# First head's shift row made on chip, proj ahead of q, shift rows sent ahead of head 1's parts: an attention and mixture-of-experts kernel

## Chip, cores and metric

One core of a Trainium2 chip. The metric is the device time of one execution in microseconds (us), the median of several runs. TensorE (PE) multiplies matrices out of SBUF into PSUM; VectorE (DVE), ScalarE (ACT) and GpSimd (POOL) work on elements; SyncE (SP) here only issues DMAs. ACT issues DMAs too. Each of these has its own in-order stream of instructions, and they wait for each other by semaphores.

## What is computed

```python
def _attn_ref(q, k, v, proj):                    # q, k, v: (2, 8, 768, 64), proj: (64, 6)
    q_bucket = sum((q @ proj > 0) * 2 ** arange(6)); k_bucket = the same of k
    scores = where(q_bucket == k_bucket, q @ k.T / sqrt(64), -1e9)
    scores = scores - max(scores)                # row by row
    attn = exp(scores); attn = attn / (sum(attn) + 1e-9)
    return attn @ v
x = attn_out as (1536, 512)
x = (silu(x @ moe_w_in)) @ moe_w_out             # 512 -> 2048 -> 512
out = top-1 mixture of 8 experts on x (512 -> 1024 -> 512), rows with x @ w_skip <= 0 passed through
```

The change touches the attention alone, and mostly its first microseconds.

## The kernel before

**Heads and pairs.** The 16 heads are worked in 8 pairs (`PAIRS`), head a = 0 or 1 of a pair. A pair has 12 steps: step s handles head s // 6 and one block of 128 keys. A step's scores are four matmuls (L672 features, L675 masks and shift), ACT takes their exponential twice (L987, L989), POOL subtracts the rounded one (L1532), and two steps later PE multiplies by the values with six matmuls (L693). Numbers in float32 are split into a high and a low float32r part so that PE can take them at full rate.

**Preparing a head.** Before a pair's scores come 37 items, in a fixed order: four T items (transpose of raw q and k, halves h = 0 and 1, L639; ACT rounds them into `hi_rows`, L975; DVE makes `lo_rows`, L1201), four J items (projection on `proj`, L643 to L645; DVE turns signs into mask rows 64 to 75 of `q_mask` and `k_mask`, L1214), 12 M items per head (scores with the mask, for the row maxima only, L654; DVE reduces each to a maximum per row, L1217) and one MT item per head (the six columns of maxima, L1225, transposed by PE, L658, floored and negated by DVE into `shift_rows`, L1220). SP then lays the shift row into row 76 (`SHIFT_ROW`) of the head's `q_lm` (`lay_shift`, L403 to L407). The scores of a head wait for its parts, its mask rows and its shift row (L664 to L666): `score_in`, `mask_in`, `shift_in`.

**Order by hand.** In the steady state the next pair's items are interleaved with this pair's matmuls (`STEP_ITEMS`, `PLACES`), and M items share the two banks of `work_ps`, so an M item waits until DVE has reduced the one two before it (L624). Pair 0 has nothing to hide behind: its T, J, head-0 M and MT items run ahead (`AHEAD`, L741 to L748), on six PSUM banks, with dummy matmuls (`stay_busy`, L733) in between; its head-1 items are spread over steps 0 to 3 (`FIRST_TODO`), three of them at place 0 of step 0, that is ahead of the first scores (L704). ACT's program for pair 0 takes each T item's rounding and then copies it into `q_mask` or `k_mask` (L1034 to L1040), then issues DMAs for head 1's features, the query masks, the key masks and, after two value casts, head 1's parts (L1041 to L1047).

**SP's queue.** SP issues one DMA after the other, each after its wait. At the start: q and k of pair 0 (four DMAs), v, the five parts of head 0 (`spread_parts`), the shift row, then q and k of pair 1 (L457 to L461). In each pair `attention_loads` (L432 to L450) issues, in this order: the last shift row of this pair, the next pair's features, the gathering of this pair's predecessor's sums, query masks, key masks, the storing of the inverse sums, the parts of head 0, the spreading of the inverse (`rden`, L422), the parts of head 1, q and k of the pair after the next (`load_qk`, L376), and the shift row of the next pair's head 0.

**Who waits for rden.** DVE's `normalise` (L1247 to L1254) of the pair before runs at steps 9 and 10, between the M reductions of those steps; it waits for both `rden` DMAs.

```python
for idx in range(AHEAD):
    if idx == FIRST_AT[_J[0]]:
        pe.wait_ge(proj_ready, 1)
    if idx == FIRST_AT[_M[0]]:
        stay_busy(24)
    if idx >= FIRST_AT[_M[6]]:
        stay_busy(5)
    prep(0, 0, idx)
stay_busy(24)
```

Of the kernel before, what the change touches and what calls it, by code (L numbers as in the profile page):

```python
# [15 lines left out]
P = 128  # L16
# [44 lines left out]
C_ID, C_UP, C_MASK = 0, P, 2 * P  # L61
C_I8 = C_MASK + 4
# [24 lines left out]
FIRST_ITEMS = _T + _J + _M[:2 * KT] + _MT[0:1] + _M[2 * KT:] + _MT[1:2]  # L87
# [31 lines left out]
def constants():  # L119
# [20 lines left out]
def build(nc, q, k, v, proj, moe_w_in, moe_w_out, moe2_w_skip, moe2_w_gate, moe2_w1, moe2_w2, const, out):  # L140
    with ExitStack() as whole:
# [139 lines left out]
        spare_ready, own_features = sem("spare_ready"), sem("own_features")  # L281
        raw_in_in = [sem(f"raw_in_in{s}") for s in (0, 1)]
# [40 lines left out]

        q_t = q.rearrange("b h (p j) d -> p (b h) (j d)", p=P)
# [21 lines left out]

        def features_to(queue, u, a):
            part_to(queue, q_mask[a], 0, hi_rows, 0, a, feature_in[a])
            part_to(queue, k_mask[u][a], 0, hi_rows, 1, a, feature_in[a])
# [8 lines left out]
        def query_masks_to(queue, u):  # L358
            for row, dst, signal in ((MROW, q_lm[u][0], mask_in[0]), (MROW2, q_lm[u][1], mask_in[1]),
                                     (MROW2, q_mask[1], masks_apart)):  # L360
# [11 lines left out]
        def _(sp):  # L372
            def load_qk(head, s=(qk_in, qk_in)):
                for raw, rows, signal in ((raw_q, q_t, s[0]), (raw_k, k_t, s[1])):
                    for a in (0, 1):
                        sp.dma_start(raw[:, :, a, :], rows[:, bass.ds(head + a, 1), :].rearrange("p o (j d) -> p (o j) d", d=D)).then_inc(signal, 16)  # L376
# [55 lines left out]
            def attention_loads(p, u, next_hp, after_hp, first=False):  # L432
# [184 lines left out]
        def _(pe):  # L617
            def prep(p, u, idx):
# [8 lines left out]
                if turns > 2 and kind == "M" and (x, h) == (0, 0):  # L627
                    pe.wait_ge(work_free, at(p, "J", 0, "k", 1) + 1)
                cols = slice(h * HALF, (h + 1) * HALF)
# [16 lines left out]
                elif kind == "M":  # L646
                    if x == 0 and h == 0:
# [4 lines left out]
                        if a == 1:  # L652
                            pe.wait_ge(masks_apart, 32 * p + 32)
                    last = pe.matmul(bank[:, 0:HALF], q_mask[a][0:SHIFT_ROW, x * P:(x + 1) * P],  # L654
                                     k_mask[u][a][0:SHIFT_ROW, cols], start=True, stop=True)
                else:
# [4 lines left out]
            def scores(p, u, s):  # L661
# [77 lines left out]
            stay_busy(36)  # L739
            pe.wait_ge(const_in, 16)  # L740
            for idx in range(AHEAD):  # L741
                if idx == FIRST_AT[_J[0]]:
# [222 lines left out]
        def _(act):  # L965
# [76 lines left out]
            act.wait_ge(work_free, at(0, "J", 0, "q", 1) + 1)  # L1042
            query_masks_to(act, 0)
            act.wait_ge(work_free, at(0, "J", 0, "k", 1) + 1)
            key_masks_to(act, 0)
            split_values(0, 0)
# [123 lines left out]
        def _(dve):  # L1170

            made = [0]

# [7 lines left out]
            link(dve.memset(proj_f[:], 0.0), proj_chain, made)  # L1181
            dve.wait_ge(proj_in, 32)
            for head, row in enumerate((MROW, MROW2)):
                dims = slice(head * D, (head + 1) * D)
                for j, of_query in enumerate((True, False)):
                    for r in (0, 1):
                        sign = 1.0 if (r == 0) == of_query else -1.0
                        dst = proj_f[dims, j, row + r * BITS:row + (r + 1) * BITS]
                        link(dve.tensor_scalar(dst, proj2[dims, :], sign, None, ALU.mult), proj_chain, made)
            link(dve.tensor_copy(proj_hi[:], proj_f[:]), proj_chain, made)  # L1190
            dve.tensor_tensor(proj_lo[:], proj_f[:], proj_hi[:].bitcast(F32), ALU.subtract).then_inc(proj_ready, 1)

            def item(p, u, idx):
# [22 lines left out]
                elif kind == "M":  # L1216
                    dve.tensor_reduce(half_max[a][:, x, h:h + 1], ps, AX.X, ALU.max).then_inc(work_free, 1)  # L1217
                else:
# [3 lines left out]
            def maxima(p, a):  # L1222

                dve.wait_ge(work_free, NI * p + at(p, "M", a, KT - 1, 1) + 1)
                dve.tensor_reduce(row_max[a][:], half_max[a][:], AX.X, ALU.max).then_inc(max_ready, 1)  # L1225

# [55 lines left out]
            for idx in range(AHEAD):  # L1282
                item(0, 0, idx)
                if item_of(0, idx)[0] == "M" and item_of(0, idx)[2:] == (KT - 1, 1):
                    maxima(0, 0)
# [108 lines left out]
            for c in range(NCH):  # L1394
# [17 lines left out]
                if c == 0:  # L1412
                    dve.tensor_copy(upper_bf[:], cst[:, C_UP:C_UP + P]).then_inc(tri_ready, 1)
# [82 lines left out]
        def _(pool):  # L1496

            for s, count in ((exp_done, 2), (probs_ready, 2), (probs_used, RING), (x_ready, 2),
                             (shift_in[0], 16), (shift_in[1], 16), (feature_in[0], 32),
# [8 lines left out]

            for u in (0, 1):
# [155 lines left out]
```

## Time and profile before

| | us |
|---|---|
| median of 3 runs (lowest to highest) | 657.51 (656.73 to 658.26) |
| the profiled execution's own time | 656.23 |
| its span in the trace | 654.3 |
| PE busy | 634.8 (97%) |
| DVE, ACT, POOL busy | 387.4, 371.4, 368.2 |
| first scores of pair 0 start | 23.9 |
| first scores of pair 1 start | 57.7 |

Times in the rows below are microseconds from the span's start. PE's busy time is that of pipelined matmuls; the chain of waits is followed back from the end, so a line in it stands for the instruction that set the time there. "SPq" and "ACTq" are DMA issues on those engines' streams, with the time that the issue took. Landing is counted from the issue.

### The profile page before, as it was taken

What the parts mean: (1) busy time and instruction counts of PE and PEld (TensorE: products, weight loads), DVE (VectorE), ACT (ScalarE), POOL (GpSimd) and SP (SyncE); (2) the same over time, 40 slices, a digit from 0 to 9 for tenths busy, and PEclk for the clock granted to TensorE, in tenths of its full rate; (3) what the DMA queues carried; (4) which work ended last, traced back from release to release, by engine and by line L of the source; (5) the groups of instructions that cost most, each with busy time, mean ns of one, the idle gap of its engine ahead of it and who ended that gap; (6) DMA issues with size and microseconds to landing.
All of it is one profiled execution on the core that took longest, in us unless ns stands there. A gap on an engine that the chain in (4) does not pass through costs nothing.

```text
span 654.3 us, 11181 instructions
## 1 busy us (share of the span) xinstructions
PE 634.8 (97%) x3479; PEld 564.5 (86%) x3479; DVE 387.4 (59%) x728; ACT 371.4 (57%) x574; POOL 368.2 (56%) x259
## 2 busy tenths in 40 slices
PE   8799999999999999999999999999999989999996
PEld 7689999999999989788888888888878878999995
DVE  6677777686867776443335777337776354654452
ACT  3466777777777779544445665446656352434440
POOL 2467898898989874265555444554444643222321
PEclk9899999999999999999999999999999989999999
DMA  7767788795959653254354544464445566999700
GB/s 166 149 131 160 164 190 171 159 196 138 231 128 221 144 140 90 56 161 128 112 141 149 160 128 160 128 224 130 145 132 173 159 248 221 403 401 347 252 31 25
DMA packets 97981, 111.17 MB, mean 170 GB/s; under 512 B 36867, under 2 KB 63715, under 8 KB 97952
## 3 DMA queue, kind: packets, MB, share of 16 engines
q1 hardware_dynamic: 95390, 105.94, 58.3%
q10 hardware_dynamic: 962, 1.78, 1.3%
q0 software_dynamic: 1600, 3.10, 1.2%
q8 instruction: 14, 0.23, 0.1%
q14 instruction: 15, 0.12, 0.0%
HBM read 76.57 MB, written 13.45 MB: 138 GB/s over the span
## 4 chain that ended last, share of the span: by engine, by line
PE 56%; issue 20%; POOL 12%; DVE 4%; DMA 3%; ACT 2%; SPq 1%; POOLq 1%; DVEq 0%; ACTq 0%
PE value_ps L693 12%; PE bank L891 9%; POOL wo_lo L1565 7%; PE bank L903 7%; PE work_ps L654 5%; PE bank L763 5%; PE score_ps L672 4%; POOL wi_lo L1561 4%; PE score_ps L675 4%; DVE half_max L1217 2%; DMA q_lm<-shift_rows 1%; PE work_ps L639 1%; PE bank L772 1%; PE bank L774 1%; PE bank L773 1%
## 5 line engine op out<-in xcount | busy, mean ns | idle before, releaser
L1532 POOL TENSOR_TENSOR probs_lo<-probs,probs_hi 128x772 fp32r<-128x772 f32 x84 | 159.5, 1902 | 39.3 <-ACT probs L989 39.2
L1565 POOL TENSOR_TENSOR wo_lo<-raw_rows,wo_hi 128x512 fp32r<-128x512 f32 x48 | 62.0, 1293 | 91.2 <-ACT wo_hi L1057 91.2
L1217 DVE TENSOR_REDUCE half_max<-work_ps 128x1 f32<-128x384 f32 x184 | 98.5, 553 | 23.7 <-PE work_ps L654 18.6
L987 ACT ACTIVATE probs_hi<-score_ps 128x768 fp32r<-128x768 f32 x96 | 78.4, 816 | 54.2 <-PE score_ps L675 53.5
L1561 POOL TENSOR_TENSOR wi_lo<-raw_rows,wi_hi 128x512 fp32r<-128x512 f32 x48 | 70.5, 1469 | 42.4 <-ACT wi_hi L1010 40.2
L1311 DVE TENSOR_TENSOR gf<-bank,sig 128x512 f32<-128x512 f32 x48 | 33.2, 691 | 100.8 <-ACT sig L1069 100.7
L1069 ACT ACTIVATE sig<-bank 128x512 f32<-128x512 f32 x48 | 28.7, 598 | 105.7 <-PE bank L763 105.6
L989 ACT ACTIVATE probs<-score_ps 128x768 f32<-128x768 f32 x96 | 77.8, 811 | 0.0
L772 PE MATMUL bank<-wo_hi,g_hi 128*128 128x512 f32 x188 | 73.1, 389 | 0.0
L773 PE MATMUL bank<-wo_lo,g_hi 128*128 128x512 f32 x188 | 73.1, 389 | 0.0
L774 PE MATMUL bank<-wo_hi,g_lo 128*128 128x512 f32 x188 | 73.1, 389 | 0.0
L693 PE MATMUL value_ps<-probs_hi,v_hi 128*128 128x386 f32 x192 | 66.8, 348 | 3.3 <-DVE probs_lo L1231 1.4
L654 PE MATMUL work_ps<-k_mask,q_mask 76*128 76x384 f32 x184 | 64.7, 354 | 1.7 <-DVE half_max L1217 1.0
L693 PE MATMUL value_ps<-probs_lo,v_hi 128*128 128x386 f32 x192 | 66.3, 345 | 0.0
L693 PE MATMUL value_ps<-probs_hi,v_lo 128*128 128x386 f32 x192 | 65.2, 340 | 0.0
L1317 DVE TENSOR_TENSOR g_lo<-gf,g_hi 128x512 fp32r<-128x512 f32 x48 | 48.7, 1014 | 22.1 <-ACT g_hi L1075 20.6
L675 PE MATMUL score_ps<-q_lm,k_mask 77*128 77x384 f32 x192 | 54.4, 341 | 0.0
L672 PE MATMUL score_ps<-q_hh,k_hl 128*128 128x384 f32 x192 | 51.0, 342 | 1.1 <-DMA q_lm<-shift_rows 1.0
L763 PE MATMUL bank<-xt_hi,wi_hi 128*128 128x512 f32 x192 | 51.6, 390 | 0.2 <-POOL wi_lo L1561 0.2
L763 PE MATMUL bank<-xt_lo,wi_hi 128*128 128x512 f32 x192 | 51.4, 389 | 0.0
L763 PE MATMUL bank<-xt_hi,wi_lo 128*128 128x512 f32 x192 | 51.3, 389 | 0.0
L1430 DVE TENSOR_TENSOR w_lo<-w_raw,w_hi 128x1024 fp32r<-128x1024 f32 x24 | 35.8, 1521 | 24.0 <-ACT w_hi L1129 20.8
(178 smaller groups left out, 1290.3 us busy)
## 6 DMA issues: line engine op xcount, KB each, us to landing
w_raw<-in_moe_w SPq DMA_DIRECT2D x8, 2048.0 KB, 11.2
raw_rows<-in_moe_w_in SPq DMA_DIRECT2D x48, 256.0 KB, 2.8
raw_rows<-in_moe_w_out SPq DMA_DIRECT2D x48, 256.0 KB, 2.7
w_raw<-in_moe_w SPq DMA_DIRECT2D x16, 512.0 KB, 3.5
w_more<-in_moe_w SPq DMA_DIRECT2D x4, 2048.0 KB, 10.6
q_hh<-hi_rows SPq DMA_DIRECT2D x30, 192.0 KB, 3.6
expert_rows<-pad_rows SPq DMA_DIRECT2D x19, 257.0 KB, 4.5
raw_q<-in_q SPq DMA_DIRECT2D x16, 192.0 KB, 4.2
```

What stands on the lines that cost most here:

```text
L654: last = pe.matmul(bank[:, 0:HALF], q_mask[a][0:SHIFT_ROW, x * P:(x + 1) * P], k_mask[u][a][0:SHIFT_ROW, cols], start=True, stop=True)
L675: last = pe.matmul(o[h], k_mask[u][a][0:SHIFT_ROW + 1, keys], q_lm[u][a][0:SHIFT_ROW + 1, cols[h]], start=False, stop=True)
L693: last = pe.matmul(value_ps[:, h, 0:HALF + 2], w[u][:, s, :], e[:, h, :], start=(j == 0 and k_ == 0), stop=(j == KT - 1 and k_ == 2))
L763: last = pe.matmul(h_ps[s][:], w[:, s, d, :], x[:, d, tok], start=(k_ == 0), stop=(k_ == 3 * DT - 1))
L772: pe.matmul(acc_ps[t][:], g_hi[:, s, rows], wo_hi[:, s, :], start=f_is_first, stop=False)
L773: pe.matmul(acc_ps[t][:], g_hi[:, s, rows], wo_lo[:, s, :], start=False, stop=False)
L774: last = pe.matmul(acc_ps[t][:], g_lo[:, s, rows], wo_hi[:, s, :], start=False, stop=f_is_last)
L987: act.activation(probs_hi[s % RING][:, :, 0:HALF], score_ps[s % 2][:, :, 0:HALF], ACT.Exp, scale=float(D) ** -0.5)
L1217: dve.tensor_reduce(half_max[a][:, x, h:h + 1], ps, AX.X, ALU.max).then_inc(work_free, 1)
L1532: pool.tensor_tensor(probs_lo[s % RING][:], probs[s % 2][:], probs_hi[s % RING][:].bitcast(F32), ALU.subtract).then_inc(probs_ready, 1)
L1561: pool.tensor_tensor(wi_lo[:, s], raw_in[:, s], wi_hi[:, s].bitcast(F32), ALU.subtract).then_inc(wi_ready, 1)
L1565: pool.tensor_tensor(wo_lo[:, s, :], raw_out[:, s, :], wo_hi[:, s, :].bitcast(F32), ALU.subtract).then_inc(wo_ready, 1)
```

## The change

Head 0 of pair 0 gets its shift row another way. DVE reduces two banks at once (`own_maxima`, one reduction of 128 x 768 per 128 queries, over both halves of the keys) and writes the result as column 76 of a 77-column tile of zeros (`spread_max`, in the memory of `xf`). PE copies the mask rows of `q_mask` into two banks of `value_ps` by a float32 matmul with the identity (`own_masks`), and adds each block of maxima as row 76 by a matmul of `spread_max` with the identity (`own_shift_row`). DVE then writes rows 64 to 76 of `q_lm[0][0]` in two operations of 13 x 384 (`own_shift`): no transpose of maxima, no shift DMA and no mask DMA for that head. Besides: `proj` arrives by one DMA, first in ACT's queue, ahead of a smaller part of the constants; the eight operations that lay it out wait only at their ends; the J items go q0, k0, k1, q1; the second half of k is loaded from ACT's queue; ACT rounds all four T items before it copies them; dummy matmuls are fewer; head 1's three M items of step 0 go behind the first scores; and in every pair SP issues `load_qk` ahead of the storing of the inverse, and the shift row of head 0 ahead of head 1's parts.

```diff
-C_ID, C_UP, C_MASK = 0, P, 2 * P
+C_ID, C_MASK, C_SHIFT = 0, P, P + 4
+C_EARLY = P + 6
...
-FIRST_ITEMS = _T + _J + _M[:2 * KT] + _MT[0:1] + _M[2 * KT:] + _MT[1:2]
+FIRST_ITEMS = _T + [_J[0], _J[2], _J[3], _J[1]] + _M[:2 * KT] + _MT[0:1] + _M[2 * KT:] + _MT[1:2]
...
+    c[:, C_SHIFT + 1] = 1.0
+    c[SHIFT_ROW, C_SHIFT:C_SHIFT + 2] = FLOOR, -1.0
...
                 spread_key_masks(p + 1, 1 - u)
+                if after_hp is not None:
+                    load_qk(pair_heads(after_hp, u))
                 if not first:
                     store_inverse(p - 1)
                 spread_parts(p + 1, 1 - u, 0)
                 if not first:
                     spread_inverse(p - 1)
+                lay_shift(p + 1, 1 - u, 0)
                 spread_parts(p + 1, 1 - u, 1)
-                if after_hp is not None:
-                    load_qk(pair_heads(after_hp, u))
-                lay_shift(p + 1, 1 - u, 0)
...
-            load_qk(0, first_in)
+            head_to(sp, raw_q, q_t, 0, 0, first_in[0])
+            head_to(sp, raw_q, q_t, 1, 1, first_in[0])
+            head_to(sp, raw_k, k_t, 0, 0, first_in[1])
             load_v(0)
-            spread_parts(0, 0, 0)
-            lay_shift(0, 0, 0)
+            sp.dma_start(cst[:, C_EARLY:C_N], const[:, C_EARLY:C_N]).then_inc(rest_in, 16)
+            sp.wait_ge(hi_ready, NTI)
+            for dst, below, j in ((q_hh[0][0], 0, 0), (q_hh[0][0], 1, 0), (k_hl[0][0], 0, 1)):
+                part_to(sp, dst, below, hi_rows, j, 0, score_in[0])
+            sp.wait_ge(work_free, NTI)
+            part_to(sp, q_lm[0][0], 0, lo_rows, 0, 0, score_in[0])
+            part_to(sp, k_hl[0][0], 1, lo_rows, 1, 0, score_in[0])
             load_qk(pair_heads(0, 1))
...
+            def own_masks(side):
+                pe.matmul(value_ps[0:SHIFT_ROW + 1, side, 0:HALF], ident[0:SHIFT_ROW, 0:SHIFT_ROW + 1],
+                          q_mask[0][0:SHIFT_ROW, side * HALF:(side + 1) * HALF].bitcast(F32), start=True, stop=False)
+            def own_shift_row(i):
+                side, j = divmod(i, KT // 2)
+                pe.wait_ge(work_free, FIRST_AT[("M", 0, i, 1)] + 1)
+                last = pe.matmul(value_ps[0:SHIFT_ROW + 1, side, j * P:(j + 1) * P], spread_max[:, i, :], ident,
+                                 start=False, stop=(j == KT // 2 - 1))
...
+                if isinstance(p, int) and (p, s) == (0, 0):
+                    pe.wait_ge(own_shift, 2)
                 for h in (0, 1):
                     last = pe.matmul(o[h], k_mask[u][a][0:SHIFT_ROW + 1, keys],
...
-                        places = [10 * i // len(todo) if s else 0 for i in range(len(todo))]
+                        places = [10 * i // len(todo) if s else 4 + 2 * i for i in range(len(todo))]
...
-            stay_busy(36)
+            stay_busy(32)
...
+                if kind == "J":
+                    stay_busy(4)
                 if idx == FIRST_AT[_M[0]]:
-                    stay_busy(24)
-                if idx >= FIRST_AT[_M[6]]:
-                    stay_busy(5)
+                    stay_busy(6)
+                if kind == "M" and h == 0 and x == KT // 2:
+                    own_masks(0)
+                    pe.wait_ge(work_free, FIRST_AT[_J[1]] + 1)
+                    own_masks(1)
                 prep(0, 0, idx)
-            stay_busy(24)
+                if kind == "M" and h == 1 and x >= KT // 2:
+                    own_shift_row(x - KT // 2)
...
-            act.dma_start(cst[:], const).then_inc(const_in, 16)
-            act.dma_start(proj2[0:D, :], proj).then_inc(proj_in, 16)
-            act.dma_start(proj2[D:P, :], proj).then_inc(proj_in, 16)
+            act.dma_start(proj2[:], proj.unsqueeze(0).to_broadcast([2, D, BITS])).then_inc(proj_in, 16)
+            act.dma_start(cst[:, 0:C_EARLY], const[:, 0:C_EARLY]).then_inc(const_in, 16)
+            head_to(act, raw_k, k_t, 1, 1, first_in[1])
             for idx in range(NTI):
                 split_high(0, idx)
+            for idx in range(NTI):
...
+                elif isinstance(p, int) and (p, a) == (0, 0):
+                    rows = slice(MROW, SHIFT_ROW + 1)
+                    for side in (0, 1):
...
+                        dve.tensor_scalar(q_lm[0][0][rows, side * HALF:(side + 1) * HALF], value_ps[rows, side, 0:HALF],
+                                          cst[rows, C_SHIFT:C_SHIFT + 1], cst[rows, C_SHIFT + 1:C_SHIFT + 2],
+                                          ALU.max, ALU.mult).then_inc(own_shift, 1)
...
+            def own_maxima(i):
+                idx = FIRST_AT[("M", 0, i, 0)]
+                both = (score_ps[0], score_ps[1], work_ps)[i % 3][:, :, 0:HALF]
...
+                dve.wait_ge(work_full, idx + 2)
+                dve.tensor_reduce(spread_max[:, i, SHIFT_ROW:SHIFT_ROW + 1], both, AX.XY, ALU.max).then_inc(work_free, 2)
```

## Rows read from the trace of the kernel before

**Rows 1.** The page, busy time by engine.
```profile
PE 634.8 (97%) x3479; PEld 564.5 (86%) x3479; DVE 387.4 (59%) x728; ACT 371.4 (57%) x574; POOL 368.2 (56%) x259
```

**Rows 2.** Windows by stage: length, busy us of PE, PEld, DVE, ACT, POOL; granted clock; DMA.
```profile
24.00:57.00 33.00, 30.46 (x168) 27.61 (x167) 24.91 (x49) 21.50 (x32) 22.21 (x13) 1.00 0.69 150
...
150.00:200.00 50.00, 49.93 (x288) 48.24 (x285) 36.12 (x71) 39.37 (x63) 43.41 (x27) 1.00 0.75 164
```

**Rows 3.** The chain that ended last, first 80 us: start, us, what.
```profile
10.53 1.29 DVE q_mask L1214 x2
...
13.57 5.67 DVE half_max L1217 x12
...
19.96 2.56 PE value_ps L736 x24
...
54.16 3.44 DMA q_lm<-shift_rows
```

**Rows 4.** Timeline of all engines, first 31 us: start, us, engine, line, operation.
```profile
0.97 4.02 PE L736 MATMUL value_ps<-spare 128*128 128x128 bf16 x36 [0.97 <-DVE spare L1180]
...
5.77 1.51 PE L639 MATMUL work_ps<-cst,raw_q 128*128 128x128 f32 x6 [0.78 <-DMA raw_q<-in_q]
...
7.41 1.54 PE L639 MATMUL score_ps<-cst,raw_k 128*128 128x128 f32 x6
...
9.44 0.47 ACT L975 CAST hi_rows<-score_ps 128x384 fp32r<-128x384 f32 x1
...
9.62 0.19 PEld L643 LDWEIGHTS score_ps<-hi_rows,proj_hi 128*128 128x128 f32 x1
...
10.14 0.19 PEld L643 LDWEIGHTS work_ps<-hi_rows,proj_hi 128*128 128x128 f32 x1
...
10.52 1.20 SPq L344 DMA_DIRECT2D q_hh<-hi_rows  x2
...
11.36 1.51 PE L736 MATMUL value_ps<-spare 128*128 128x128 bf16 x24
...
13.30 1.12 SPq L344 DMA_DIRECT2D k_hl<-lo_rows  x1
...
24.37 0.51 PE L675 MATMUL score_ps<-q_lm,k_mask 77*128 77x384 f32 x2
...
24.92 0.81 ACT L987 ACTIVATE probs_hi<-score_ps 128x768 fp32r<-128x768 f32 x1 [7.82 <-PE score_ps L675]
```

**Rows 5.** Groups by line and shape, PE, whole span: count, busy us, mean ns.
```profile
L932 PE MATMUL bank<-ht_x,y 128*128 128x128 f32 x32 | 5.6, 356 | 0.0
```

**Rows 6.** DMA issues, first 30 us: out<-in, queue, count, KB each, median us to landing.
```profile
k_hl<-lo_rows SPq DMA_DIRECT2D x1, 192.0 KB, 6.6
```

**Rows 7.** Windows around the first scores, columns as in rows 2.
```profile
17.90:19.50 1.60, 0.00 (x0) 0.00 (x0) 1.50 (x4) 0.00 (x0) 0.81 (x1) 1.00 0.98 177
19.50:22.55 3.05, 2.97 (x26) 2.94 (x27) 0.28 (x1) 0.00 (x0) 0.00 (x0) 0.50 1.00 210
```

**Rows 8.** PE's waits, whole span: total us, times, longest.
```profile
PE score_ps L672 <- DMA q_lm<-shift_rows: 1.0, 3, 0.7
```

**Rows 9.** Timeline of SP's queue in pair 3.
```profile
130.64 0.99 SPq L417 DMA_DIRECT2D inverse_rows<-inverse  x2
...
135.42 1.76 SPq L422 DMA_DIRECT2D rden<-inverse_rows  x2
...
141.43 1.76 SPq L376 DMA_DIRECT2D raw_q<-in_q  x2
143.29 1.37 SPq L376 DMA_DIRECT2D raw_k<-in_k  x2
```

**Rows 10.** Timeline of DVE and PE in pair 3, steps 8 and 9.
```profile
143.26 1.06 DVE L1253 SCALAR_TENSOR_TENSOR xf<-un,rden 128x384 f32<-128x384 f32 x1
...
144.84 0.44 PE L654 MATMUL work_ps<-k_mask,q_mask 76*128 76x384 f32 x1
```

**Rows 11.** The tile rden: its DMAs over the whole span.
```profile
DMA to landing us min/median/max: 3.2/4.2/4.4
```

More of the change, by code:

```diff
@@ L58 @@
 NOWHERE = 1 << 20
-C_ID, C_UP, C_MASK = 0, P, 2 * P
-C_I8 = C_MASK + 4
+C_ID, C_MASK, C_SHIFT = 0, P, P + 4
+C_EARLY = P + 6
+C_UP = C_EARLY
+C_I8 = C_UP + P
 C_LT = C_I8 + E
@@ L345, in part_to, with head_to @@
                             part[a * D:(a + 1) * D, j, :].bitcast(F32)).then_inc(signal, 16)
+        def head_to(queue, raw, rows, head, a, signal):
+            queue.dma_start(raw[:, :, a, :], rows[:, bass.ds(head, 1), :].rearrange("p o (j d) -> p (o j) d", d=D)).then_inc(signal, 16)
         def features_to(queue, u, a):
@@ L356, in parts_to, with query_masks_to @@
             part_to(queue, k_hl[u][a], 1, lo_rows, 1, a, score_in[a])
-        def query_masks_to(queue, u):
+        def query_masks_to(queue, u, first=False):
             for row, dst, signal in ((MROW, q_lm[u][0], mask_in[0]), (MROW2, q_lm[u][1], mask_in[1]),
-                                     (MROW2, q_mask[1], masks_apart)):
+                                     (MROW2, q_mask[1], masks_apart))[int(first):]:
                 queue.dma_start(dst[MROW:SHIFT_ROW, :].bitcast(F32),
@@ L372, in _, with load_qk @@
         def _(sp):
-            def load_qk(head, s=(qk_in, qk_in)):
-                for raw, rows, signal in ((raw_q, q_t, s[0]), (raw_k, k_t, s[1])):
+            def load_qk(head):
+                for raw, rows in ((raw_q, q_t), (raw_k, k_t)):
                     for a in (0, 1):
-                        sp.dma_start(raw[:, :, a, :], rows[:, bass.ds(head + a, 1), :].rearrange("p o (j d) -> p (o j) d", d=D)).then_inc(signal, 16)
+                        head_to(sp, raw, rows, head + a, a, qk_in)
             def load_v(head):
@@ L617, in _ @@
         def _(pe):
+            def own_masks(side):
[6 more added lines that the diff above has]
+                                 start=False, stop=(j == KT // 2 - 1))
+                if i == KT // 2 - 1:
+                    last.then_inc(shift_full, 1)
+                return last
             def prep(p, u, idx):
@@ L628, in prep @@
                     pe.wait_ge(work_free, at(p, "J", 0, "k", 1) + 1)
+                if turns > 2 and kind == "M" and (x, h) == (KT // 2, 0):
+                    pe.wait_ge(work_free, at(p, "J", 0, "q", 1) + 1)
                 cols = slice(h * HALF, (h + 1) * HALF)
@@ L655, in prep @@
                                      k_mask[u][a][0:SHIFT_ROW, cols], start=True, stop=True)
+                elif isinstance(p, int) and (p, a) == (0, 0):
+                    for i in range(KT // 2, KT):
+                        last = own_shift_row(i)
                 else:
@@ L1041, in _ @@
             features_to(act, 0, 1)
-            act.wait_ge(work_free, at(0, "J", 0, "q", 1) + 1)
-            query_masks_to(act, 0)
             act.wait_ge(work_free, at(0, "J", 0, "k", 1) + 1)
             key_masks_to(act, 0)
+            act.wait_ge(work_free, at(0, "J", 0, "q", 1) + 1)
+            query_masks_to(act, 0, first=True)
             split_values(0, 0)
@@ L1170, in _ @@
         def _(dve):
-            made = [0]
             def link(ins, s, count):
@@ L1180, in _ @@
             dve.memset(spare[:], 0.0).then_inc(spare_ready, 1)
-            link(dve.memset(proj_f[:], 0.0), proj_chain, made)
-            dve.wait_ge(proj_in, 32)
+            dve.memset(proj_f[:], 0.0).then_inc(proj_chain, 1)
+            dve.wait_ge(proj_chain, 1)
+            dve.wait_ge(proj_in, 16)
             for head, row in enumerate((MROW, MROW2)):
@@ L1217, in item @@
                     dve.tensor_reduce(half_max[a][:, x, h:h + 1], ps, AX.X, ALU.max).then_inc(work_free, 1)
+                elif isinstance(p, int) and (p, a) == (0, 0):
+                    rows = slice(MROW, SHIFT_ROW + 1)
+                    for side in (0, 1):
+                        if side == 0:
+                            dve.wait_ge(shift_full, 1)
+                        else:
+                            dve.wait_ge(work_full, idx + 1)
+                        dve.tensor_scalar(q_lm[0][0][rows, side * HALF:(side + 1) * HALF], value_ps[rows, side, 0:HALF],
+                                          cst[rows, C_SHIFT:C_SHIFT + 1], cst[rows, C_SHIFT + 1:C_SHIFT + 2],
+                                          ALU.max, ALU.mult).then_inc(own_shift, 1)
+                    dve.wait_ge(own_shift, 2)
+                    dve.sem_inc(work_free, 1)
                 else:
@@ L1281, in _ @@
             dve.wait_ge(const_in, 16)
-            for idx in range(AHEAD):
+            for idx in range(FIRST_AT[_M[0]]):
                 item(0, 0, idx)
-                if item_of(0, idx)[0] == "M" and item_of(0, idx)[2:] == (KT - 1, 1):
-                    maxima(0, 0)
+            for i in range(KT):
+                own_maxima(i)
+            item(0, 0, FIRST_AT[_MT[0]])
             pair(0, 0, first=True)
@@ L1412, in _ @@
                 if c == 0:
+                    dve.wait_ge(rest_in, 16)
                     dve.tensor_copy(upper_bf[:], cst[:, C_UP:C_UP + P]).then_inc(tri_ready, 1)
@@ L1507, in apart @@
                 pool.sem_inc(pool_waits, 1)
+            pool.memset(spread_max, 0.0).then_inc(spread_ready, 1)
             for u in (0, 1):
```

13 lines of the change are left out of this document (10 added, 3 removed).

## Prediction

> **What bounds the kernel now.** The page first: PE is busy for 97% of the span [rows 1], so only stretches in which PE does not work, or works on dummies, can give time back. The windows by stage say where those are. In a steady stretch of attention PE is busy 49.93 of 50 us, in pair 0 it is 30.46 of 33 [rows 2], and before 24 us it is mostly dummies and preparation. The chain of waits says what sets the first scores: DVE's masks, twelve reductions of 5.67 us in all, then PE's 24 dummies, and at the next pair's start the landing of a shift row, 3.44 us after its issue at 54.16 [rows 3]. The timeline gives the single steps [rows 4].
>
> So the change can win in three places: until the reductions start, in them, and behind them. It can win a little at the pair borders, and it can lose wherever SP's new order makes something else late.
>
> **Until the reductions start.** The q transposes wait for raw_q until 5.77 [rows 4]; the bytes ahead of it stay about the same (fewer constants, half of k instead), so I leave this, with 0.5 us either way as bound. The k transposes began at 7.41, the q ones end at 7.28: 0.1 at most from the second queue for k. ACT's last rounding started at 9.44, 0.5 after the transposes ended at 8.95, because a copy for the masks stood in front; without it, it starts near 8.9. Then the four J items: PE's weight loads show one each 0.52 us (9.62, 10.14), and four dummies at 0.063 (24 in 1.51) add 0.25 to each [rows 4]. From about 8.9 that makes 4 x 0.77, to 12.0. DVE's four mask operations of 0.65 (two in 1.29 [rows 3]) follow a J item each, the last ending near 12.6. The first two M items lie beside that last mask, so the reductions start near 12.7, not 13.57: **-0.85**. Bounds: 0, if the dummies and J items run at the rate of the first dummies (36 in 4.02, 0.112 each [rows 4]), and -1.4, if the q load lands 0.5 earlier. Laying out proj is off the path as soon as its DMA goes first: it ends before lo_rows of q. The J order matters because M items of the first half of the queries need only q0, k0 and k1.
>
> **The reductions.** Twelve of 384 columns take 5.67, 0.47 each [rows 3]. No row shows 768 columns out of two banks on DVE. Upper bound: twice 0.47, 0.945. Lower: ACT takes 0.47 for 384 columns and 0.81 for 768 [rows 4], 1.72 times, which makes 0.81. I take the middle, 0.88, six of them 5.28: **-0.4** (0 to -0.8). The Trainium skill's page VectorE: DVE Perf Modes (The TRN2 errata) gives an operation out of PSUM 120 cycles plus one per column at 0.96 GHz; by it one reduction of 768 would take 0.925 and the six 5.55, an estimate, a gain of 0.1. But by it 384 columns take 0.525, and back to back the trace has 0.47, so I stay with the rows.
>
> Beside them PE makes the new matmuls. Float32 of 128 columns costs 5.6 / 32 = 0.175 [rows 5]; the two mask copies of 384 columns so 0.53 each, 1.05 together, beside three reductions of 2.6 us. The last three M pairs still come in time. If that cover goes because PE is at its lower rate, 2.1 us, the fourth reduction is late by up to 1.2.
>
> **Behind the reductions.** Before, from the end at 19.24 to the first mask-and-shift matmul at 24.37 [rows 3, 4] went 5.13 us: row maxima, transpose, floor, a shift DMA, and in its shadow 24 dummies and three M items. Now: the last shift matmul hides beside the first of two 13 x 384 operations. Nearest row: the 44-row q mask, 1.29 for two [rows 3]; with 0.25 for the semaphores 1.55. **-3.6** (bounds -3.9 and -3.2). The feature matmuls of the scores run earlier, in the wait, if head 0's parts are there. Their last DMA was issued at 13.30 and took 6.6 [rows 4, 6], so 19.9. Its chain starts with hi_ready, first issue at 10.52, now near 9.3: landing near 18.6, and the shift needs 19.5. It fits by less than a microsecond.
>
> The first mask-and-shift matmul so moves from 24.37 to 19.5, **-4.85**. Two things take some back. Head 1's three M items now follow the first scores, and with two banks the third waits for a reduction, ahead of step 1's scores. The exponentials, which ran without a gap, get one: **+0.5** (0 to 1.3, three reductions less their overlap). And the clock: PE had nothing to do from 17.9 to 19.5, and from 19.5 to 22.55 its granted clock was 0.50, that is 1.2 GHz [rows 7]. That stretch held dummies, 24 in 2.56 [rows 3], and cost nothing. Now PE is idle for most of 16 to 19, without dummies, and what a low stretch would hold is scores and M items: 14 matmuls of 0.18 in two steps, 2.5 us more if all of them ran at half rate. Part hides behind waits for DVE: **+0.9** (0 to 2.5).
>
> **Shift rows ahead.** PE's waits for a shift row at a pair's start come to 1.0 us in three places [rows 8]. It was sent behind four loads, after 144.66 in pair 3 [rows 9], at 54.16 for pair 1 [rows 3]; now it goes ahead of them, some 3 us earlier: **-1.0** (bound 0, if the exponentials are next in line).
>
> **load_qk ahead of the inverse.** This is the price. In pair 3 the inverse is stored from 130.64, the two rden issues start at 135.42 and about 136.3, the second lands 4.2 later [rows 9, 11], at 140.5, and normalise starts at 143.26 [rows 10]: 2.75 to spare. The four loads take 1.76 + 1.37 and two gaps, 3.3 [rows 9]. Store, parts and rden all move back by that, so normalise would wait 0.55. Queued behind it on DVE are the M reductions of steps 9 and 10, and PE's M item at 144.84 had already just waited for one of them (0.44 instead of 0.34) [rows 10]: what DVE loses, PE loses. Bounds: landing 3.2 after the issue [rows 11], no wait; landing 4.4 and issues that take 3.7, 1.1. An emptier queue should issue faster, so I take 0.28. Five pairs (1 to 5) both load and normalise: **+1.4** (0 to 5.5).
>
> The data of those loads is the other half. The Trainium skill's page DMA: Bandwidth & Descriptors (Two DMAs through the same engine are not ordered) says that within one queue of a DMA engine descriptors start in order. By that rule rden's data stand behind the loads' four times 192 KB too, and what counts is the time to move them, not to issue them; no row here shows rden behind such a load.
>
> **Sum.** -4.85 + 0.5 + 0.9 - 1.0 + 1.4 = -3.05. The profiled execution took 656.23, so 653.2; the median of the runs lies 1.28 higher, so the forecast is **654.5**. The measurement of this kernel can tell about 0.2%, 1.3 us, from no change.
>
> **Rivals.**
> *The inverse becomes the wait* (slower). What counts is not SP's issue but the transfer: four loads of 192 KB, 0.79 MB, take 3.7 to 4.4 us at the 210 and 177 GB/s that the full DMA engines moved [rows 7]. Against 2.75 to spare that is 0.95 to 1.65 per pair, 4.8 to 8.3 in five; with the other terms, -4.45, a time of 657.9 to 661.4, near 658.9 for 1.15 per pair. It outweighs the gain from 0.89 per pair. For it: the reductions at steps 9 and 10 leave DVE no room. Against: data and issue overlap, the parts' issue of 3.5 us runs while the loads move. 0.12. The rule of the Trainium skill's page DMA: Bandwidth & Descriptors, told above, would have it so.
> *No late inverse, clock up* (faster). rden lands in 3.2 and PE stays at 2.4 GHz: -5.35, 652.2. For it: the low stretch came behind 1.6 us without a single matmul [rows 7], and now shift matmuls stand in between. Against: they fill little of that time. 0.2.
> *Head 0's parts land last.* Loads of pair 1 now share the queues from 13 us on; if the last part still lands at 19.9, scores start 0.9 later: 655.4. 0.15.
> *The copies starve DVE*: PE at half rate through the M items, +1.2: 655.7. 0.08.
> That the change does nothing is not a case: the shift DMA is gone from pair 0.
>
> **Numbers.** The forecast case has 0.45 (own range 653.0 to 656.2). Range 651.6, the fast rival with some of the lower bounds, to 657.6, the forecast with 0.9 lost per pair. Faster by over 0.2%: the fast rival and most of the forecast and of the two late cases, 0.77; slower: most of the inverse rival, 0.10; within: the rest, 0.13.
>
> **What would show it.** Reductions starting at 12.7 with 0.88 each; first mask-and-shift matmul near 19.5; a granted clock of 0.50 over the first scores; no wait for a shift row at a pair's start; DVE's normalise waiting for rden by some tenths in pairs 1 to 5. The forecast is wrong if that wait is near 1 us, or if the scores wait for a part's DMA past 20.4.

## The result, and the profile after

The changed kernel takes **665.38 us** (median of 15 runs, 659.32 to 666.46) against 657.51 for the kernel before on the same chip: ratio **1.010**, 95% interval 1.0084 to 1.0116. It is slower, where 654.5 was forecast. The profiled execution took 665.46, its span is 663.6, 9.3 us longer than that of before. The medians lie 7.9 apart: the profiled execution of before, 656.23, was 1.3 below its median, and "The head and the clock" below shows where it gained that.

**The head.** The timeline of the first 23 us answers to [rows 4] (start, us, engine, line, operation; in brackets the idle time before and what ended it):

```profile
0.73 1.46 ACTq L1077 DMA_DIRECT2D proj<-in_proj  x1
...
2.23 0.38 ACTq L1078 DMA_DIRECT2D cst<-in_const  x1
2.64 0.64 ACTq L356 DMA_DIRECT2D raw_k<-in_k  x1
...
6.08 0.88 PE L674 MATMUL work_ps<-cst,raw_q 128*128 128x128 f32 x6 [1.51 <-DMA cst<-in_const]
...
8.72 1.54 PE L674 MATMUL score_ps<-cst,raw_k 128*128 128x128 f32 x6 [1.77 <-DMA raw_k<-in_k]
...
10.45 0.67 PE L678 MATMUL score_ps<-hi_rows,proj_hi 128*128 128x384 f32 x1
...
15.12 1.82 DVE L1294 TENSOR_REDUCE xf<-score_ps 128x1 f32<-128x768 f32 x2 [0.16 <-PE score_ps L689]
...
20.46 0.44 PE L645 MATMUL value_ps<-cst,xf 128*77 128x128 f32 x2 [0.42 <-DVE xf L1294]
...
20.94 1.27 DVE L1273 TENSOR_SCALAR q_lm<-value_ps,cst 13x384 fp32r<-13x384 f32 x2 [0.54 <-PE value_ps L645]
...
22.26 1.01 PE L715 MATMUL score_ps<-q_lm,k_mask 77*128 77x384 f32 x2 [1.00 <-DVE q_lm L1273]
```

The first mask-and-shift matmul stands at 22.26 instead of 24.37 [rows 4]: 2.1 earlier, not 4.85. The q transposes now wait for the constants, which ACT issues only behind the 1.46 us that the issue of proj takes. The k transposes wait until 8.72 for the half of k that follows in the same queue. It is issued at 2.64, no later than that half was before, but it lands 6.03 later, where both halves took 4.4 to 4.5 from SP's queue before. The chain that ended last shows it:

```profile
2.64 6.03 DMA raw_k<-in_k
```

**The rest.** Windows of stages and of pairs, columns as in [rows 2]. A pair's window runs from DVE's copy of the predecessor's second head (`un`) to the same copy one pair on; in the kernel before, pairs 1 to 5 measured this way take 30.12, 30.29, 30.16, 30.04 and 29.92, all at a granted clock of 1.00, and the copy that opens pair 1 starts at 63.19.

```profile
15.12:20.40 5.28, 4.44 (x24) 3.01 (x22) 5.28 (x6) 0.93 (x2) 1.95 (x2) 1.00 1.15 205
20.46:22.26 1.80, 0.80 (x4) 0.48 (x4) 1.27 (x2) 0.00 (x0) 0.00 (x0) 0.91 1.28 202
22.10:32.35 10.25, 9.45 (x26) 7.78 (x27) 4.94 (x10) 4.54 (x6) 4.13 (x3) 0.51 0.81 144
...
65.73:98.96 33.23, 31.40 (x170) 29.75 (x170) 22.75 (x43) 23.10 (x38) 26.65 (x17) 0.95 0.72 161
98.96:130.47 31.51, 29.74 (x172) 28.57 (x171) 23.34 (x43) 23.12 (x38) 26.62 (x17) 1.00 0.75 169
130.47:163.46 32.99, 31.22 (x172) 30.15 (x171) 23.24 (x43) 23.10 (x38) 26.56 (x17) 0.95 0.72 160
163.46:193.15 29.69, 29.69 (x172) 28.57 (x171) 21.78 (x44) 23.00 (x38) 26.55 (x17) 1.00 0.80 178
193.15:222.85 29.70, 29.70 (x172) 28.59 (x171) 22.06 (x43) 22.99 (x38) 26.64 (x17) 1.00 0.81 178
```

This is the whole account of these two profiles. Pair 0 opened 2.1 early, yet pair 1's mark comes at 65.73, 2.5 late: between the two, 4.65 were lost, and in that stretch the granted clock was 0.51, close to 1.2 GHz, for 10.25 us with 9.45 of matmuls in it (before, 0.50 for 3.05 us, over dummies [rows 7]). Pairs 1 to 3 lose 3.11, 1.22 and 2.83, and pairs 4 and 5 gain 0.35 and 0.22. Up to 222.85 that makes 9.13 of the 9.3.

**What pairs 1 to 3 lose it to.** The waits of the whole span, then the timeline of POOL, DVE and PE in pair 3 (answering to [rows 10]):

```profile
PE work_ps L689 <- DVE half_max L1265: 6.0, 5, 1.8
...
DVE xf L1322 <- DMA rden<-inverse_rows: 2.4, 4, 1.0
```

```profile
149.77 1.01 POOL L1600 TENSOR_TENSOR v_lo<-raw_v,v_hi 128x384 fp32r<-128x384 f32 x1
150.74 1.83 POOL L1605 TENSOR_TENSOR probs_lo<-probs,probs_hi 128x772 fp32r<-128x772 f32 x1
...
150.82 2.17 DVE L1322 SCALAR_TENSOR_TENSOR xf<-un,rden 128x384 f32<-128x384 f32 x1 [0.61 <-DMA rden<-inverse_rows]
...
152.91 1.64 DVE L1265 TENSOR_REDUCE half_max<-work_ps 128x1 f32<-128x384 f32 x3
153.51 0.44 PE L689 MATMUL work_ps<-k_mask,q_mask 76*128 76x384 f32 x1 [1.77 <-DVE half_max L1265]
```

Normalise waits for rden by 0.61, and then lasts 2.17 where it took 1.06 [rows 10]. It ends at 152.99, 0.42 after the POOL instruction that began 0.08 before it (150.74 + 1.83 = 152.57). In pairs 1 and 2 it waits 1.02 and 0.52, lasts 1.76 and 2.26, and ends 0.41 after POOL's instruction too. The M reduction behind it starts late, and PE, which has only two banks for M items, stands for 1.77. So a wait of 0.6 became one of 1.8 on PE. PE stands for 1.77 in pair 1 (at 89.00) and in pair 2 (at 122.00) as well.

Normalise meets a POOL instruction in the kernel before too, but a shorter one with less of it left: `v_lo`, which it entered 0.36 after its start. And pair 4 of the kernel after has normalise late by 0.28, still inside `v_lo`:

```profile
142.90 1.01 POOL L1527 TENSOR_TENSOR v_lo<-raw_v,v_hi 128x384 fp32r<-128x384 f32 x1
```

```profile
182.76 1.01 POOL L1600 TENSOR_TENSOR v_lo<-raw_v,v_hi 128x384 fp32r<-128x384 f32 x1
183.49 0.70 DVE L1322 SCALAR_TENSOR_TENSOR xf<-un,rden 128x384 f32<-128x384 f32 x1 [0.28 <-DMA rden<-inverse_rows]
```

The first line is of the kernel before, in pair 3. In both cases normalise ends 0.41 to 0.42 after `v_lo`, and pair 4 takes 29.69. So the price is a step: a delay that ends before POOL takes up `probs_lo`, some 0.6 after normalise's old start, costs nothing, and the next 0.1 costs 1.8 on PE.

The Trainium skill's page SBUF — State Buffer (SBUF: two separate sides) says that a DVE operation with two SBUF inputs and a GpSimd operation that reads SBUF share one pair of ports as "an exclusive lock", held by whoever starts first for its whole instruction. By that rule normalise (`un` and `rden`) waits out POOL's subtraction, and the trace agrees with its 0.41 to 0.42 us.

### The profile page after: what moved, and what is told of

The parts are those of the page before. It is cut to its first block, busy times and chain, and to the rows that moved or that the text cites. A ratio compares the mean times of both kernels' runs of the same rounds, so it can differ in the third digit from the quotient of the medians.

```text
span 663.6 us, 11082 instructions
## 1 busy us (share of the span) xinstructions
PE 638.5 (96%) x3429; PEld 567.4 (85%) x3429; DVE 392.7 (59%) x722; ACT 371.8 (56%) x574; POOL 369.1 (56%) x260
## 3 DMA queue, kind: packets, MB, share of 16 engines
q10 hardware_dynamic: 1692, 1.76, 1.3%
## 4 chain that ended last, share of the span: by engine, by line
PE 51%; issue 21%; POOL 13%; DMA 6%; DVE 3%; SPq 2%; ACT 1%; POOLq 1%; ACTq 0%; DVEq 0%
PE value_ps L733 12%; PE bank L937 9%; POOL wo_lo L1638 7%; PE bank L949 7%; POOL wi_lo L1634 5%; PE work_ps L689 4%; PE score_ps L715 4%; PE score_ps L710 4%; PE bank L809 4%; DMA rden<-inverse_rows 2%; SPq L351 2%; PE work_ps L674 1%; DMA q_mask<-q_mask 1%; DVE half_max L1265 1%; DMA raw_k<-in_k 1%
## 5 line engine op out<-in xcount | busy, mean ns | idle before, releaser
L1265 DVE TENSOR_REDUCE half_max<-work_ps 128x1 f32<-128x384 f32 x180 | 96.4, 554 | 25.8 <-PE work_ps L689 20.5
L689 PE MATMUL work_ps<-k_mask,q_mask 76*128 76x384 f32 x184 | 66.5, 365 | 6.9 <-DVE half_max L1265 6.0
L715 PE MATMUL score_ps<-q_lm,k_mask 77*128 77x384 f32 x192 | 56.3, 351 | 1.0 <-DVE q_lm L1273 1.0
```

The lines of the kernel that those rows point to most:

```text
L715: last = pe.matmul(o[h], k_mask[u][a][0:SHIFT_ROW + 1, keys], q_lm[u][a][0:SHIFT_ROW + 1, cols[h]], start=False, stop=True)
```

## Experiments

**1. SP's order, undone and alone.** e1 is the kernel after with `attention_loads` in the order of before; e3 is the kernel before with the new order alone; e2 is the kernel after with only the shift row left ahead of head 1's parts.

```diff
 # e1, from after (e3 is the reverse edit, from before)
-                if after_hp is not None:
-                    load_qk(pair_heads(after_hp, u))
                 if not first:
                     store_inverse(p - 1)
...
-                lay_shift(p + 1, 1 - u, 0)
                 spread_parts(p + 1, 1 - u, 1)
+                if after_hp is not None:
+                    load_qk(pair_heads(after_hp, u))
+                lay_shift(p + 1, 1 - u, 0)
 # e2, from after: load_qk goes behind spread_parts(..., 1), lay_shift stays ahead of it
```

> The changed kernel with attention_loads in its old order (load_qk and the shift row of head 0 behind head 1's parts, as before). Theory A: most of the loss is the new order of SP's queue: rden lands late in pairs 1 to 3, DVE's normalise then falls behind a GpSimd operation that is already running, PE waits for DVE and its clock drops. Then the distances of pairs 1 to 3 return from 33.2, 31.5 and 33.0 us to about 30.2 and the time to 658 to 659, the 2.5 us lost in pair 0 staying. Theory B: the order is harmless, and the loss is the first head's new shift row with its low clock and what follows from it: 663 to 666.

> The kernel before with the new order of SP's queue alone. Theory A: normalise waits for rden and for GpSimd in some of pairs 1 to 5, 1.2 to 3 us each in three or four of them, less 1.0 for the shift rows: 660 to 665. Theory B: 656 to 658.

> The changed kernel with load_qk back behind head 1's parts, but the shift row of head 0 still ahead of them. Theory A: as with the whole old order, and PE's waits for shift rows, 1.0 us in all before, go: 657 to 658.5. If the shift row's place, and not that of load_qk, is what makes something late: 661 to 665.

e1: 659.75, just above the range of theory A, ratio 1.0043 (1.0028 to 1.0058); pairs 1 to 3 take 30.86, 29.98 and 30.13, normalise lasts 1.06 to 1.10 again and waits for no DMA. e3: 661.4, ratio 1.0084 (1.0057 to 1.0112). So the order of SP alone costs most of what the change costs, on either head. Its waits in e3 are the two that the kernel after shows:

```profile
PE work_ps L654 <- DVE half_max L1217: 4.4, 4, 1.8
...
DVE xf L1253 <- DMA rden<-inverse_rows: 3.3, 4, 1.9
```

e2 came out as neither theory had it: 688.27, ratio 1.0485 (1.0467 to 1.0504). Its waits say why:

```profile
PE work_ps L674 <- DMA raw_k<-in_k: 18.8, 6, 4.0
```

The shift row's issue waits for a result late in the pair, and load_qk now stands behind it and behind the parts: the next T items wait for k. Either load_qk goes ahead of the shift row, or the shift row waits its turn.

**2. The head and the clock.** e4 is the kernel before without the 24 dummies that follow MT. e5 and e6 are the kernel after with the old SP order, to keep the pairs out of it: e5 with dummies in the gaps that PE now has (12 ahead of k's transposes, where its expectation says 8), e6 with the early constants ahead of proj and all of k on SP.

```diff
 # e4, from before
                 prep(0, 0, idx)
-            stay_busy(24)
 # e5, from e1: 12 dummies ahead of the k transposes, 12 (zeros, added into value_ps)
 # ahead of each of the last three shift matmuls, 12 behind them
+                if idx == 2:
+                    stay_busy(12)
...
+                        stay_busy_at(value_ps[:, 1], 12, rows=SHIFT_ROW + 1)
                         last = own_shift_row(i)
...
+            stay_busy_at(score_ps[1][:, 0], 12, first=True)
 # e6, from e1
             head_to(sp, raw_k, k_t, 0, 0, first_in[1])
+            head_to(sp, raw_k, k_t, 1, 1, first_in[1])
...
-            act.dma_start(proj2[:], proj.unsqueeze(0).to_broadcast([2, D, BITS])).then_inc(proj_in, 16)
             act.dma_start(cst[:, 0:C_EARLY], const[:, 0:C_EARLY]).then_inc(const_in, 16)
-            head_to(act, raw_k, k_t, 1, 1, first_in[1])
+            act.dma_start(proj2[:], proj.unsqueeze(0).to_broadcast([2, D, BITS])).then_inc(proj_in, 16)
```

> The kernel before without the 24 dummy matmuls behind the first head's maxima. If they only fill a wait, no change within 0.5 us. If they are what brings PE's clock back before the first scores, pair 0 runs at a granted clock of 0.50 for a stretch of 3 to 10 us after them, as the changed kernel's does from 22 to 32 us, and the time is 2 to 5 us longer: 659 to 662.

> The changed kernel in SP's old order, with dummy matmuls on zeros where its PE waits: 8 ahead of k's transposes, 12 ahead of each of the last three shift matmuls, 12 behind them. If the low clock is what costs the first head its gain: no granted clock of 0.50 over pair 0's first steps, first mask-and-shift matmul near 21.5, and 655 to 657, 3 to 5 us less than the same kernel without them. If the clock is a side effect, and the new way to the shift row itself is slow: 659 to 661.

> The changed kernel in SP's old order, with the early constants ahead of proj on ACT's queue and the second half of k ahead of v on SP's queue. If moving these loads is what made the transposes late (6.07 and 8.72 in place of 5.77 and 7.41): k's transposes near 7.4, all until the first scores 1.2 us earlier, 658 to 659. If the late k only covers something else: 659.5 to 660.5.

e4: 659.81, ratio 1.0041 (1.0025 to 1.0057). The dummies that "cost nothing" were worth 2.7 us. e5: 655.96, ratio 0.996 (0.9943 to 0.9977); the time is in its range, but a low stretch is left. e6: 656.33, ratio 0.9985 (0.9968 to 1.0002), below its range: the loads give back more than the 1.2 us expected of them, and as it moves both loads at once, it does not tell which of them does. The windows of the low stretch, first of e1, then of e4, e5 and e6:

```profile
25.20:35.40 10.20, 9.71 (x30) 9.03 (x30) 5.81 (x11) 3.93 (x7) 5.51 (x3) 0.50 0.43 82
```

```profile
21.80:32.10 10.30, 8.80 (x26) 7.92 (x27) 4.26 (x8) 4.54 (x6) 4.06 (x3) 0.51 0.62 132
```

```profile
24.55:31.37 6.82, 6.81 (x22) 6.30 (x21) 3.42 (x7) 3.02 (x4) 4.56 (x3) 0.52 0.79 145
```

```profile
21.40:31.60 10.20, 8.99 (x27) 7.47 (x26) 4.83 (x9) 4.54 (x6) 4.33 (x3) 0.51 0.73 125
```

Without dummies ahead of the first scores, the stretch at half clock lies on some 9 to 10 us of real matmuls, in the kernel of before as in the new one. In e6 the transposes stand at 5.57 and 7.11 and the first mask-and-shift matmul at 20.88, 3.5 earlier than before, and the time is that of before all the same: what the head gains, the clock takes.

The profile of before is a lucky one here. Five more profiles have its head with its dummies (e3, e7, e9, e10, e11), and in all five the half clock does not fall on the dummies but lies for 6.8 us on the first scores and what follows. The windows of e7 and e11:

```profile
24.45:31.25 6.80, 6.79 (x22) 6.28 (x21) 3.35 (x6) 4.54 (x6) 4.06 (x3) 0.50 0.65 135
```

```profile
24.95:31.75 6.80, 6.79 (x22) 6.28 (x21) 3.35 (x6) 4.54 (x6) 4.15 (x5) 0.50 0.67 140
```

From the first mask-and-shift matmul to pair 1's mark these five take 40.3 to 41.4 us, the profile of before 38.8, the kernel after 43.5. So of the 4.65 us lost there, 1.5 to 2.5 are the luck of the profile of before, and 2.1 to 3.2 are the change. Over all 14 profiles the stretch near the first scores lasts 10.2 us in the six without dummies behind the reductions (after, e1, e2, e4, e6, e12) and 6.8 or less in the eight with them.

The head's own gain varies too: its first mask-and-shift matmul stands at 22.26 in the kernel after, but at 23.3 to 23.8 in e1, e2 and e12, whose head is the same, against 24.1 to 24.9 with the head of before.

**3. Keeping the shift row early and rden in time.** e7 is the kernel before with SP's order inverse, parts of head 0, rden, load_qk, shift row, parts of head 1. e8 is the kernel after with that order, the loads of e6 and the dummies of e5 (6 ahead of the k transposes).

```diff
 # e7, from before
                 if not first:
                     spread_inverse(p - 1)
-                spread_parts(p + 1, 1 - u, 1)
                 if after_hp is not None:
                     load_qk(pair_heads(after_hp, u))
                 lay_shift(p + 1, 1 - u, 0)
+                spread_parts(p + 1, 1 - u, 1)
```

> The kernel before with another order of SP's queue alone: inverse, head 0's parts, rden, then load_qk, the shift row, head 1's parts. If it was load_qk ahead of rden that made normalise late, and load_qk behind the shift row that made q and k late: no wait for rden, none for raw_q or raw_k at the pairs' starts, the waits for the shift row gone, 655.5 to 656.5. If any earlier place of load_qk costs: 658 or more.

> The changed kernel with all three mends: rden, then load_qk, then the shift row in SP's queue; early constants ahead of proj and k whole on SP's queue; dummies where PE waits. If the three causes are apart and all there is: first mask-and-shift matmul near 20.5 at full clock, no waits at the pairs' starts, 652.5 to 655, faster than the kernel before. If the new way to the shift row has no gain of its own: 656 to 657.

e7: 655.96, ratio 0.9971 (0.9957 to 0.9985). Normalise never waits for rden, and lasts 1.06 to 1.10 in each pair; one wait for a shift row is left, 1.1 us. **e8: 653.72, ratio 0.9936 (0.9911 to 0.9962)**, below both kernels. Its windows from the first mask-and-shift matmul on:

```profile
21.17:31.40 10.23, 8.88 (x48) 7.60 (x48) 6.83 (x14) 6.40 (x9) 6.75 (x4) 1.00 0.81 144
...
150.00:200.00 50.00, 50.00 (x286) 48.29 (x285) 37.67 (x75) 38.87 (x60) 43.86 (x27) 1.00 0.83 172
```

In this execution the clock stays at 1.00 over the first scores, and PE is busy for 50.00 of 50 us later on. It is one of the two fastest of six, 650.95 and 649.77, both with a mean granted clock of 0.996; the other four took 652.94 to 655.24 at 0.989 to 0.991, so there the clock was lower for a while, and no trace shows where.

**4. The price of a late normalise, by itself.** e9 leaves SP alone and holds normalise in the kernel before by one wait, until POOL has taken its second `v_lo`; e10 also cuts POOL's subtraction in two. e11 is the control, e12 the kernel after with the same cut.

```diff
 # e9 and e10, DVE
                     if of_x in (0, 1) and not first:
+                        if of_x == 0 and not last:
+                            dve.wait_ge(v_ready, 2 * p + 4)
                         normalise(p - 1, 1 - u, of_x)
 # e10, e11 and e12, POOL
-                pool.tensor_tensor(probs_lo[s % RING][:], probs[s % 2][:], probs_hi[s % RING][:].bitcast(F32),
-                                   ALU.subtract).then_inc(probs_ready, 1)
+                for h in (0, 1):
+                    ins = pool.tensor_tensor(probs_lo[s % RING][:, h, :], probs[s % 2][:, h, :],
+                                             probs_hi[s % RING][:, h, :].bitcast(F32), ALU.subtract)
+                ins.then_inc(probs_ready, 1)
```

> The kernel before with one added wait: DVE's first normalise of each pair 1 to 6 waits for POOL's second v_lo, behind which POOL starts its next probs_lo at once. SP's order is the old one, so rden is in time. Theory (a late normalise falls behind a whole POOL instruction): it starts some 0.6 to 0.8 us later than before, level with POOL's probs_lo, lasts 1.8 to 2.4 instead of 1.06 and ends about 0.4 after that instruction; PE's M items wait for half_max for over 5 us in all (1.0 before), and the time is 661 to 669. Rival (only the lateness counts): it still lasts 1.06, at most 0.7 in each of six pairs is lost, 657 to 661.

> The same, and POOL subtracts each probs_lo in two halves of 386 columns (only the second signals). Theory: the held normalise gets in after the first half, lasts 1.0 to 1.5, and the time is at least 2 us below that of the held kernel with whole instructions. Rival: the same time as that kernel within 1.3 us.

> The control: the kernel before with POOL's subtraction in two halves and no added wait. Both: 656 to 659.5, since POOL is busy for 56% only.

> The kernel after with POOL's subtraction in two halves. Theory: the late normalises of pairs 1 to 3 last 1.0 to 1.5 instead of 1.76 to 2.26, PE's waits for half_max fall from 6.0 us to under 3.5, and the time comes down to 661 to 664. Rival (the loss is the lateness of rden and the clock): 664 to 667 as before, with the waits at 5 to 6.

e9: **669.66**, ratio 1.0186 (1.0154 to 1.0217), just above the range of the theory. Its timeline in pair 3, its waits, and its windows of pairs 1 and 2:

```profile
150.12 1.84 POOL L1534 TENSOR_TENSOR probs_lo<-probs,probs_hi 128x772 fp32r<-128x772 f32 x1
...
150.39 1.99 DVE L1253 SCALAR_TENSOR_TENSOR xf<-un,rden 128x384 f32<-128x384 f32 x1 [0.80 <-POOL v_lo L1529]
...
152.90 0.44 PE L654 MATMUL work_ps<-k_mask,q_mask 76*128 76x384 f32 x1 [1.78 <-DVE half_max L1217]
```

```profile
PE work_ps L654 <- DVE half_max L1217: 11.5, 8, 1.8
```

```profile
65.06:96.57 31.51, 29.73 (x172) 28.58 (x171) 23.05 (x44) 23.11 (x38) 26.60 (x17) 1.00 0.76 169
96.57:129.86 33.29, 31.51 (x172) 30.09 (x171) 22.99 (x44) 23.12 (x38) 26.56 (x17) 0.95 0.74 160
```

One wait of 0.80 on DVE, with rden long there, makes the picture of the kernel after: normalise ends 0.42 after POOL's instruction, PE stands 1.78, and the pairs take 31.5, or 33.3 with the clock at 0.95.

e10: 663.12, ratio 1.008 (1.0052 to 1.0107), 6.5 below e9. In pair 3:

```profile
147.87 1.01 POOL L1535 TENSOR_TENSOR probs_lo<-probs,probs_hi 128x386 fp32r<-128x386 f32 x1
...
148.13 1.16 DVE L1253 SCALAR_TENSOR_TENSOR xf<-un,rden 128x384 f32<-128x384 f32 x1 [0.98 <-POOL v_lo L1529]
...
149.82 0.44 PE L654 MATMUL work_ps<-k_mask,q_mask 76*128 76x384 f32 x1 [1.13 <-DVE half_max L1217]
```

The wait is as long, but POOL's first half ends at 148.88, and normalise 0.41 behind it. e11: 658.71, ratio 1.0006 (0.9992 to 1.0021): the cut by itself does nothing that can be told from the noise. e12: **661.2**, ratio 1.0047 (1.0034 to 1.0061) against the 1.0084 to 1.0116 of the kernel after, and level with e1, which undoes SP's order. Its waits, POOL's `v_lo` and normalise in pairs 2 and 3, and its windows of these pairs:

```profile
DVE xf L1322 <- DMA rden<-inverse_rows: 1.9, 4, 0.8
PE work_ps L689 <- DVE half_max L1265: 1.8, 3, 1.1
```

```profile
117.61 1.01 POOL L1600 TENSOR_TENSOR v_lo<-raw_v,v_hi 128x384 fp32r<-128x384 f32 x1
...
118.35 0.69 DVE L1322 SCALAR_TENSOR_TENSOR xf<-un,rden 128x384 f32<-128x384 f32 x1 [0.44 <-DMA rden<-inverse_rows]
...
147.58 1.02 POOL L1600 TENSOR_TENSOR v_lo<-raw_v,v_hi 128x384 fp32r<-128x384 f32 x1
...
148.38 0.64 DVE L1322 SCALAR_TENSOR_TENSOR xf<-un,rden 128x384 f32<-128x384 f32 x1 [0.50 <-DMA rden<-inverse_rows]
```

```profile
98.19:128.16 29.97, 29.84 (x172) 28.53 (x171) 21.90 (x43) 23.00 (x38) 27.99 (x29) 1.00 0.79 177
128.16:158.12 29.96, 29.83 (x172) 28.54 (x171) 21.84 (x43) 22.99 (x38) 28.28 (x29) 1.00 0.80 176
```

Normalise still waits 0.44 and 0.50, but POOL is still at `v_lo` when it starts, with 0.27 and 0.22 left, and normalise ends 0.42 after that, as it does in the kernel before. These pairs take 29.97 and 29.96. (Pair 1, 0.78 late, meets a half of `probs_lo`: normalise takes 1.33 there and the pair 31.16.) The lateness itself costs nothing; what it runs into costs 1.2 to 3.1 a pair, the lower clock behind it included.

## Why the prediction was wrong

The sum was -3.05 and the spans give +9.3. Point by point:

- **Until the reductions** (-0.85): they start at 15.12, 1.55 later than before, a miss of 2.4. "At most 0.1 from the second queue for k" failed: k's half on ACT's queue, behind proj and the constants, lands 6.03 after its issue instead of 4.4 to 4.5, and J starts at 10.45, 1.55 after the 8.9 reckoned with. Laying out proj was costed, its DMA's 1.46 us of issue in front of the constants was not. The J items then ran partly at a granted clock of 0.53 (8.46 to 11.87), 0.7 more. e6, with both loads put back, has the transposes at 5.57 and 7.11.
- **The reductions** (-0.4) were right: six in 5.28 us, as said. That the middle of two bounds, 4.86 and 5.67, met it to the hundredth is luck. By the Trainium skill's page VectorE: DVE Perf Modes (The TRN2 errata) they would have been 5.55, an estimate; the measurement is below it.
- **Behind the reductions** (-3.6): 1.86 from 20.40 to 22.26, so -3.27. The last shift matmul does not hide beside the first of DVE's two operations: both are behind DVE's wait for the whole MT item, and DVE stood 0.54.
- **Fill and clock** (+1.4, bound 3.8): 4.65 lost. That the low stretch would fall on real work was said; that it would be as short as the one over the dummies, 3.05 us, was the error. It lasted 10.25. The term's bound of 2.5 came from counting only the matmuls of a stretch of the old length. That dummies ahead of the scores shorten it, e4 shows by taking them away and e5 by putting them in, 6.8 us. The other part of the miss is the base: that the stretch of before "cost nothing" held for the one profile read, and five others with the same head pay 1.5 to 2.5 us there.
- **Shift rows ahead** (-1.0): the wait is gone in the profile after, and where nothing else interferes, in pairs 4 and 5, the gain is 0.35 and 0.22. e7, with rden in time, gains 0.24 to 0.51 in each of pairs 1 to 5, 2.0 in all, twice the term, which counted only PE's waits for the rows; as e7 moves load_qk too, how much of it is the shift row's is not shown.
- **load_qk ahead of the inverse** (+1.4, bound 5.5): this is the largest failure, since pairs 1 to 3 lost 7.2. The delay was forecast well: rden is issued 15.00 after the pair's mark instead of 11.82, 3.2 later (3.3 said), and normalise waits 0.61 in pair 3 (0.28 said, bound 1.1), in four pairs 2.4 in all. The emptier queue did help, by 0.25 (the four loads take 2.98 instead of 3.23), but normalise starts only 0.2 after rden's landing, which the 2.75 to spare left out. The longest wait, 1.02 in pair 1, is the sign that the prediction named for being wrong. "What DVE loses, PE loses" was the wrong step. PE lost more in three pairs and nothing in the fourth: behind a wait past the end of `v_lo` stands a POOL instruction of 1.83 that DVE must wait out, which adds 0.7 to 1.2 to normalise, and after two of the three waits on PE a stretch of 3.4 us at a granted clock of 0.52 or 0.53, 1.5 to 1.7 more. e9 shows the first without SP's order and e10 and e12 take it away by cutting POOL's instruction.

The rival that ended slower, "the inverse becomes the wait", had the place and the sign, but the wrong mechanism: rden lands 4.0 after its issue at the median, 4.2 before [rows 11], so the loads' data do not delay it, and the rule named there from the Trainium skill's page DMA: Bandwidth & Descriptors gave it no longer transfer here. What the loads do delay is the storing of the inverse right behind them: in pair 3 it lands 2.7 to 3.0 after its issue, 1.7 before, and that is over before rden is issued. "Head 0's parts land last" fell, since the first scores waited for DVE's shift row and for no DMA. "The copies starve DVE" fell with the 5.28. "No late inverse, clock up" failed in both halves.

What stays open: why PE's wait of 1.77 is followed by a low clock in pairs 1 and 3 and not in pair 2 (in e9, alike, in pairs 2 and 4 of six), and why the half-clock stretch of before's head falls on the dummies in one profile and on the scores in five.

## What to carry to other kernels

Slack on an in-order engine has an edge: ask not only by how much an instruction will be late, but which instruction of the other engine will then have started. Where DVE reads two SBUF operands and POOL runs long instructions, half a microsecond can cost two on PE; cutting POOL's instruction, or getting the DMA out before other loads, is the cheap cure. And dummies that lie in a wait are not free to take away: here they shortened the half-clock stretch over the work behind them. Last, one profile of the kernel before is one draw: what it shows at no cost, look for in a second execution.

## What the runs showed of the hardware

- A DVE operation with two SBUF operands that meets a running POOL subtraction ended 0.41 to 0.42 us after it, in the kernel after (1.83 us instruction), in e9 (1.84), in e10 (1.01), and in the kernel before behind `v_lo` (1.01). With no POOL instruction beside it, the same operation took 0.60.
- A half-clock stretch over the first scores lasted 10.2 to 10.3 us in the kernel after, e1, e4 and e6, 6.8 us in e5, e7 and e11, where PE was busy all through it (6.79 of 6.80 in e7), and about 3.4 us (90.40 to 93.80, granted clock 0.53) after a single stop of PE in a pair.
- Back to back, reductions of 768 columns out of two banks follow each other every 0.86 to 0.88 us, though each is shown with 0.95.
